# The turned attention result in the bank of dots and masks; first minimum behind a block of values in halves, its exponential in halves too, one per bank

## The diff under test

1. `fold_o` writes to bank 7 and no longer to bank 6, and `store_x` reads it there. The values wait for the copy `o_stored` only; `fold_o` waits for the earlier reading, and for the masks or their copy.
2. On DVE `store_x` moves from ahead of the second minimum of a head to behind the copy `store_right(n, 5)`. On TensorE the turn of the mask moves from ahead of step 5 to behind the first step of the next head; it and the dots wait for `store_x`.
3. Of tiles 0 and 3 of each head the minimum is taken bank by bank, the first as soon as its half of the scores is there, and a third reduction joins the two. The exponential is taken as two of 128x384, each with its own row sum; scores and turns that need one bank alone wait for its half.

```diff
+        def dotting(n):
+            return n % 2 == 0 and n // 2 + 2 < UNITS_M
+        def masking(n):
+            return n % 2 == 1 and n // 2 + 2 < UNITS_M
 # ACT, exponent
+                if t % R == 0:
+                    if n < 2:
+                        act.wait_ge(eps_set, 2)
+                    for hf, done in ((0, half_exp_ready), (1, exp_ready)):
+                        nc.scalar.activation(prob[t % 2][:, R * hf:R * hf + R, :].rearrange("p j c -> p (j c)"),
+                                             ps[:, 2 * (t % 2) + hf, 0:HALF], ACT.Exp,
+                                             bias=row_min[:, col:col + 1], scale=-1.0,
+                                             accum_out=row_sum[:, col, 2 * hf:2 * hf + 1]).then_inc(done, 1)
+                    return
 # DVE, minimum
+                if t % R == 0:
+                    done = 2 * n + t // R
+                    dve.wait_ge(half_scored, done + 1)
+                    nc.vector.tensor_reduce(half_rows[:, 0:1], ps[:, 2 * (t % 2), 0:HALF], axis=AX.X,
+                                            op=ALU.min).then_inc(half_min_ready, 1)
+                    dve.wait_ge(score_ready, g + 1)
+                    nc.vector.tensor_reduce(half_rows[:, 1:2], ps[:, 2 * (t % 2) + 1, 0:HALF], axis=AX.X,
+                                            op=ALU.min).then_inc(half_min_ready, 1)
+                    dve.wait_ge(half_min_ready, 2 * done + 2)
+                    nc.vector.tensor_reduce(row_min[:, col:col + 1], half_rows[:, :], axis=AX.X,
+                                            op=ALU.min).then_inc(min_ready, 1)
+                    return
 # DVE, head
                 step(n, s, 4)
+                minimum(m, 1 - s, 1)
+                store_right(n, 5)
                 if n:
                     store_x(n - 1)
-                minimum(m, 1 - s, 1)
-                store_right(n, 5)
                 minimum(m, 1 - s, 2)
 # TensorE, scores
-                if g >= 2:
-                    pe.wait_ge(exp_ready, g - 1)
                 for hf in range(2):
+                    if g >= 2:
+                        if hf == 0 and (g - 2) % R == 0:
+                            pe.wait_ge(half_exp_ready, (g - 2) // R + 1)
+                        else:
+                            pe.wait_ge(exp_ready, g - 1)
...
+                    if t % R == 0 and hf == 0:
+                        last.then_inc(half_scored, 1)
 # TensorE, turn
-                pe.wait_ge(exp_ready, g + 1)
+                if hf == 0 and t % R == 0:
+                    pe.wait_ge(half_exp_ready, g // R + 1)
+                else:
+                    pe.wait_ge(exp_ready, g + 1)
 # TensorE, values
                     if n:
-                        pe.wait_ge(x_stored, AHEAD + n)
+                        pe.wait_ge(o_stored, n)
 # TensorE, fold_o
                 pe.wait_ge(o_stored, n + 1)
+                if n:
+                    pe.wait_ge(x_stored, AHEAD + n)
+                if dotting(n):
+                    pe.wait_ge(mask_ready, 2 * (n // 2 + 2) + 2)
+                if masking(n):
+                    pe.wait_ge(mask_stored, n // 2 + 3)
                 for r in range(R):
-                    last = nc.tensor.transpose(ps[:, O_BANK, r * P:(r + 1) * P], o_s[:, r * P:(r + 1) * P], ident)
+                    last = nc.tensor.transpose(ps[:, FOLD_BANK, r * P:(r + 1) * P], o_s[:, r * P:(r + 1) * P],
+                                               ident)
 # TensorE, head
                 step(n, s, 4)
                 if n:
                     fold_o(n - 1)
-                if n % 2 and u < UNITS_M:
-                    turn_mask(u)
                 step(n, s, 5)
                 step(nxt, 1 - s, 0)
-                if n % 2 == 0 and u < UNITS_M:
+                if masking(n):
+                    pe.wait_ge(x_stored, AHEAD + n)
+                    turn_mask(u)
+                if dotting(n):
+                    if n:
+                        pe.wait_ge(x_stored, AHEAD + n)
                     dots(u)
                 values(n, VALUES_AT[0][1])
```

More of the change, by code:

```diff
@@ L119, in build @@
         row_min = sb(att, "row_min", [2 * NT])
-        row_sum = sb(att, "row_sum", [2 * NT, 2])
+        row_sum = sb(att, "row_sum", [2 * NT, 3])
+        half_rows = sb(att, "half_rows", [2])
         den = sb(att, "den", [2, R])
@@ L190, in build @@
         cen_turned = sem("cen_turned")
-        score_ready = sem("score_ready")
+        score_ready, half_scored = sem("score_ready"), sem("half_scored")
         turn_ready = sem("turn_ready")
@@ L196, in build @@
         mask_turned = sem("mask_turned")
-        min_ready = sem("min_ready")
+        min_ready, half_min_ready = sem("min_ready"), sem("half_min_ready")
         right_stored = sem("right_stored")
@@ L211, in build @@
         cen_dup, cen_built = sem("cen_dup"), sem("cen_built")
-        exp_ready = sem("exp_ready")
+        exp_ready, half_exp_ready = sem("exp_ready"), sem("half_exp_ready")
         left_stored = sem("left_stored")
@@ L310, in z_count @@
             return ZS * b + Z_ORDER[b].index(m) + 1
-        O_BANK = 6
+        O_BANK, FOLD_BANK = 6, 7
+        def dotting(n):
+            return n % 2 == 0 and n // 2 + 2 < UNITS_M
+        def masking(n):
+            return n % 2 == 1 and n // 2 + 2 < UNITS_M
         ZS = 2 * KC + 1
@@ L491, in _ @@
             nc.gpsimd.memset(row_sum[:, :, 1], SUM_EPS).then_inc(eps_set, 1)
+            nc.gpsimd.memset(row_sum[:, :, 2], 0.0).then_inc(eps_set, 1)
             def high(dst, src):
@@ L976, in denominator @@
                 rows = slice(6 * s + R * a, 6 * s + R * a + R)
-                dve.wait_ge(eps_set, 1)
+                dve.wait_ge(eps_set, 2)
                 nc.vector.tensor_reduce(den[:, a, :], row_sum[:, rows, :], axis=AX.X,
@@ L990, in store_x @@
                 nc.vector.tensor_tensor(x[:, s, :, at:at + D].rearrange("p (a r) d -> p a r d", a=2),
-                                        ps[:, O_BANK, 0:HALF].rearrange("p (r a d) -> p a r d", r=R, a=2),
+                                        ps[:, FOLD_BANK, 0:HALF].rearrange("p (r a d) -> p a r d", r=R, a=2),
                                         rden[:, s, :, :].unsqueeze(3).broadcast_to([P, 2, R, D]),
@@ L1011, in head @@
                 u = n // 2 + 2
-                dotting, masking = n % 2 == 0 and u < UNITS_M, n % 2 == 1 and u < UNITS_M
                 step(n, s, 4)
+                minimum(m, 1 - s, 1)
+                store_right(n, 5)
                 if n:
                     store_x(n - 1)
-                minimum(m, 1 - s, 1)
-                store_right(n, 5)
                 minimum(m, 1 - s, 2)
@@ L1024, in head @@
                 store_right(m, 1)
-                if dotting:
+                if dotting(n):
                     largest_dot(u)
```

## The program it belongs to

```python
# B, H, S, D = 2, 8, 768, 64; 16 clusters
q_assign = argmax(einsum('bhsd,hcd->bhsc', q_n, c_n))      # q_n, k_n, c_n: rows of length 1
k_assign = argmax(einsum('bhsd,hcd->bhsc', k_n, c_n))
mask = q_assign[:, :, :, None] == k_assign[:, :, None, :]
scores = where(mask, q @ k.T / sqrt(D), -1e9)
attn = exp(scores - max(scores))
attn = attn / (sum(attn) + 1e-9)
x = attn @ v                                               # to (B, S, H * D)
u = x + real(fft(fft(x, axis=1), axis=2))
u = u + relu(layer_norm(u) @ w_ch1) @ w_ch2
h = relu(u @ w_in)
out = (h * sigmoid(conv3(h))) @ w_out
```

## The kernel as it stood

| | |
|---|---|
| median of three runs | 691.3 us (690.43 to 691.5) |
| the profiled execution's own time | 691.09 us |
| its span | 688.9 us |
| mean granted clock of TensorE | 0.993 of full speed |
| TensorE busy | 679.2 us (99% of the span) |
| DVE busy | 331.9 us (48%) |
| ACT busy | 272.4 us (40%) |
| row minimum, 128x768, L906 on DVE | 96 times, 955 ns each |
| exponential, 128x768, L687 on ACT | 96 times, 902 ns each |
| left copy, 128x384, L698 on ACT | 96 times, 487 ns each |
| right copy, 128x384, L914 on DVE | 96 times, 548 ns each |
| reading of the folded result, 128x384, L990 on DVE | 0.55 us |
| sum of 128x6 to 128x3, L978 on DVE | 0.15 us |

### Profiler output for the unedited kernel

How to read it: one execution, slowest core, us unless ns; L and a number is a source line. 1 busy time by engine, 2 the same in 40 slices (tenths; PEclk the granted TensorE clock), 3 DMA queues, 4 the chain that set the end, 5 groups by cost and what they waited for, 6 DMA issues and landing times.

```text
span 688.9 us, 9621 instructions
## 1 busy us (share of the span) xinstructions
PE 679.2 (99%) x3666; PEld 552.9 (80%) x3666; DVE 331.9 (48%) x598; ACT 272.4 (40%) x522; POOL 232.1 (34%) x252
## 2 busy tenths in 40 slices
PE   8899999999999999999999999999999999999998
PEld 7677776777767789888888888888888899988886
DVE  4876786767867639733113211141111589944300
ACT  4766667666667622111111111121111387734411
POOL 5645869648584050788300000000150160000000
PEclk7999999999999999999999999999999999999999
DMA  5454445425543200333100000010130520000111
GB/s 179 134 139 98 126 123 130 113 74 123 139 131 98 70 1 32 90 109 108 30 1 0 1 1 0 1 62 0 50 134 1 183 62 1 1 31 16 47 46 47
DMA packets 26493, 47.03 MB, mean 68 GB/s; under 512 B 3792, under 2 KB 10832, under 8 KB 26448
## 3 DMA queue, kind: packets, MB, share of 16 engines
q1 hardware_dynamic: 23392, 38.08, 19.7%
q0 software_dynamic: 2912, 7.95, 3.7%
q10 hardware_dynamic: 144, 0.39, 0.2%
HBM read 35.98 MB, written 3.15 MB: 57 GB/s over the span
## 4 chain that ended last, share of the span: by engine, by line
PE 94%; DVE 4%; ACT 1%; issue 0%; POOL 0%; DVEq 0%; POOLq 0%
PE ps L1568 19%; PE ps L1534 19%; PE ps L1630 10%; PE ps L1337 10%; PE ps L1323 9%; PE ps L1616 9%; PE ps L1312 6%; PE ps L1313 5%; PE ps L1414 2%; PE ps L1267 1%; PE ps L1384 1%; PE ps L1346 1%; PE ps L1469 1%; PE ps L1284 0%; DVE xt_l L1197 0%; PE ps L1553 0%
## 5 line engine op out<-in xcount | busy, mean ns | idle before, releaser
L1145 DVE SCALAR_TENSOR_TENSOR hid_l<-ps,hid_h 128x512 fp32r<-128x512 f32 x48 | 33.2, 692 | 197.4 <-ACT hid_h L800 197.4
L906 DVE TENSOR_REDUCE row_min<-ps 128x1 f32<-128x768 f32 x96 | 91.6, 955 | 58.7 <-PE ps L1313 57.8
L800 ACT ACTIVATE hid_h<-ps 128x512 fp32r<-128x512 f32 x48 | 28.7, 598 | 223.7 <-PE ps L1534 223.7
L687 ACT ACTIVATE prob<-ps,row_min 128x768 f32<-128x768 f32 x96 | 86.6, 902 | 17.7 <-DVE row_min L906 16.7
L1323 PE MATMUL ps<-cst,prob 128*128 128x128 f32 x576 | 83.1, 274 | 0.7 <-DVE pt L914 0.6
L1312 PE MATMUL ps<-k,q 80*128 80x384 f32 x192 | 75.2, 392 | 1.1 <-ACT prob L687 0.8
L1568 PE MATMUL ps<-w_h,hid_h 128*128 128x512 f32 x192 | 76.2, 397 | 0.0
L1323 PEld LDWEIGHTS ps<-cst,prob 128*128 128x128 f32 x576 | 68.3, 141 | 9.7 <-issue 4.6
L1568 PE MATMUL ps<-w_h,hid_l 128*128 128x512 f32 x192 | 75.6, 394 | 0.0
L1568 PE MATMUL ps<-w_l,hid_h 128*128 128x512 f32 x192 | 74.7, 389 | 0.0
L1337 PE MATMUL ps<-pt,v_n 128*64 128x384 f32 x384 | 68.8, 494 | 0.0
(11 more groups left out here) (175 smaller groups left out, 1370.0 us busy)
## 6 DMA issues: line engine op xcount, KB each, us to landing
w_raw<-in_moe_w_ch SPq DMA_DIRECT2D x24, 256.0 KB, 2.6
raw_d<-in_q SPq DMA_DIRECT2D x8, 384.0 KB, 3.4
v_n<-in_v SPq DMA_DIRECT2D x16, 192.0 KB, 2.5
out<-out_s SPq DMA_DIRECT2D x12, 256.0 KB, 2.0
raw_qk<-in_k SPq DMA_DIRECT2D x15, 192.0 KB, 3.3
raw_qk<-in_q SPq DMA_DIRECT2D x15, 192.0 KB, 3.6
q<-q SPq DMA_DIRECT2D x15, 192.0 KB, 3.1
k<-k SPq DMA_DIRECT2D x15, 192.0 KB, 3.8
```

Of the source, the lines that this page charges most:

```text
L687: nc.scalar.activation(prob[t % 2][:, :, :].rearrange("p (h j) c -> p h (j c)", h=2), ps[:, 2 * (t % 2):2 * (t % 2) + 2, 0:HALF], ACT.Exp, ...
L906: nc.vector.tensor_reduce(row_min[:, col:col + 1], ps[:, 2 * (t % 2):2 * (t % 2) + 2, 0:HALF], axis=AX.XY, op=ALU.min).then_inc(min_ready, 1)
```

## A guess before measuring

TensorE, busy 99% of the span, bounds the kernel, so only short attention gaps can be won: 8 heads at 0.18 us and 7 at 0.2 give 2.8, cut to 2.1 off 691.3; predicted 689.2 us, range 686.5 to 693.0.

## Timing with the edit

New time over old: 0.9969, so close to no change.

The changed kernel takes 688.72 us where the kernel before took 690.54 us (medians of 20 runs each on the same chip); the ratio is 0.9969, 95% interval 0.996 to 0.9978, so about 2.1 us (690.54 x 0.0031) are gone; the medians themselves lie 1.8 us apart. One of the changed kernel's 20 runs took 2357.48 us and is left out of the ratio.

What follows compares the result with a forecast made beforehand.

Steps and rivals of the forecast that it cites:

- The gap of 0.28 us closes: TensorE's wait for the exponential behind a head's first block of values: half exponentials would end before TensorE is free, closing 0.28 us.
- The left copy slips behind a second read; 0.13 us of the 0.28 stay: Same place: a second accumulator read of 0.19 us delays ACT's left copy past its need; 0.13 us expected to stay.
- The first half exponential takes 0.49 us: On ACT, same place: the first half exponential takes 0.49 us and ends with its read near 137.6, before TensorE's 137.8.
- Moving the reading of the folded result behind a copy gains 0.11 us: On DVE, the 0.55 us reading ahead of a minimum moves behind the copy, which then ends 0.11 us earlier.
- The new wait ahead of the dots: TensorE's dots now wait for the moved reading; claimed to just about hide, no size given.
- Another 0.1 us from DVE behind values, in the same heads: Behind values, DVE gains another 0.1 us in the heads where the reading moves behind the copy.
- The mask's move gains 0.05 us: Moving the mask's turn on TensorE trades an earlier step for a wait on the reading: 0.05 us per head.
- The sum: Whole kernel: 8 heads at 0.18 us and 7 at 0.2 us give 2.8 us gained.
- The cut from 2.8 to 2.1 us: Whole kernel: some of the 2.8 us would be eaten by unseen waits, leaving 2.1 us off 691.3.
- The other side: Extra read and reduction in 32 split tiles cost TensorE about 0.15 us each, 4.5 us, giving 695.8 us; slower 0.17.

## Looking back

### Why the prediction was right, and which of its steps missed

A head has six tiles of 128 queries; a tile is two halves of 384 keys, one bank each. A step of TensorE computes the scores of the tile two ahead and turns (transposes) the exponentials of the current one, the left half and then the right half. DVE takes the minimum of each row and copies the right half of what was turned; ACT takes the exponential and copies the left half. A half can only be turned when the copy of that half of the tile before has emptied its bank. Twice a head TensorE multiplies by the values; their result is turned back and read by DVE, here called the reading. Ahead of the first of these blocks, the odd heads have the dots with the cluster centres and the even heads the turn of a mask. Heads and tiles are counted by the scores that a step begins with; "the attention stretch" is the time from the first scores of head 2 to those of the last tile of head 15, 193.33 us in the trace before and 190.85 us after.

The main cause of the 2.1 us is the splitting in halves: with minimum and exponential of tiles 0 and 3 in halves alone the kernel took 688.0 us against 690.89 us (0.9956), with banks and order changed alone 690.95 us (0.9994). Its largest part lies ahead of tile 5's scores in nine heads, a step that went from 1.66 to 1.37 us. Two waits in a row stood there: 0.10 us in the turns for DVE's right copy, which stood behind a whole minimum, and 0.20 us in the scores for the exponential of tile 3. Of the second, 0.12 us come back in the next step. The minimum's halves carry more than the exponential's: beside the changed banks and order they took 1.44 us off the stretch (192.98 to 191.54 us), the exponential's 0.79 us (192.98 to 192.19 us).

- **"The gap of 0.28 us closes": right in size, half right in cause.** It closed by 0.29 us. The forecast took it for one wait, for the exponential; 0.10 us of it were the wait for the right copy. So both halves were needed: with the minimum alone in halves the step took 1.57 us and the scores waited for the exponential as long as before (idle 0.19 us), with the exponential alone in halves it took 1.47 us and the turns still waited for the copy. By their times the kernel with only the minimum in halves (0.9957) can't be told from the changed one (0.9969). The forecast had two reductions of 0.55 us and a third of 0.15 us end 0.1 us earlier than one of 0.96 us; the exponential did start 0.10 us earlier in the kernel with only the minimum in halves.
- **"The left copy slips behind a second read; 0.13 us of the 0.28 stay": the size was near (0.17 us), the mechanism was there but small.** The 0.13 us were meant as gain: with 0.05 us for the mask they make the 0.18 us per head of its sum. So 0.15 us were charged to the left copy. What is given back, 0.12 us, comes from two waits. The scores of the second bank wait for the second half exponential, 0.07 to 0.08 us, gone when its row sum was dropped; the forecast put this one at nothing. And the turns wait for ACT's left copy, 0.04 us: their first weight load starts 0.11 us behind the copy's end in all eight heads. The forecast's step left out a third limiter as well, DVE's right copy, which had its slack from the very wait that was to close: the weight load behind it started 0.28 to 0.29 us behind its end before and 0.12 us behind it after, as close as any load that waits for it. So with both reads dropped, ACT and its left copy came 0.2 us earlier, and the step kept 3.73 us, 0.08 us more than the 3.65 us of before.
- **"The first half exponential takes 0.49 us": too short, and made good by luck.** I took the copy's time; it takes 0.57 to 0.58 us. But its read overlaps it by 0.1 us where the forecast put one behind the other, so both together end 0.66 us behind their start (134.86 to 135.52), against 0.68 us forecast. The two halves with their reads occupy ACT for 1.12 us (134.86 to 135.98) where the whole one occupied 0.89 us (137.04 to 137.93). The Trainium skill, ScalarE: Activation LUTs, section What ACT_TABLE_LOAD costs, has an activation with a 128x1 bias operand cost about 93 ns more than one with constants; the trace agrees (0.57 us with the row minimum as bias, 0.49 us for the copy of the same size).
- **"Moving the reading of the folded result behind a copy gains 0.11 us" in the head with dots: right in size, not the only way to it.** The stretch from tile 2 to 3 there shrank by 0.10 us; but it shrank as much with the reading in its old place and only the halves made, since the minimum of tile 0 then ends 0.1 us earlier. The two are not to be added. The new wait ahead of the dots hides, as forecast: their first weight load is idle for 0.17 us in both kernels.
- **"Another 0.1 us from DVE behind values, in the same heads": right.** The step from tile 5 on is 0.09 us shorter in five heads of the stretch, 3.82 to 3.73 us, and the gain vanished with the minimum whole again. It is the same wait of the turns for the right copy: their fourth weight load starts 0.12 us behind the copy's end before and after, and the copy comes 0.1 us earlier.
- **"The mask's move gains 0.05 us": wrong in sign.** The steps of tiles 0 to 3 take 7.21 us in place of 7.15, in six heads, since the mask's turn now waits for the reading (ended 130.34, turn begun 130.39).
- **The sum** had 8 heads at 0.18 us and 7 at 0.2 us, 2.8 us. The trace has nine gains of 0.29 us with eight losses of 0.12 us behind them, five gains of 0.19 us, three of 0.09 us and six losses of 0.07 us: 2.5 us. The cut from 2.8 to 2.1 us had no row behind it, and that it met the 2.1 us of the ratio (1.5 to 2.8 by its interval) is luck; the misses were of 0.1 us each and of both signs.
- **The other side**, 0.15 us lost in each of 32 split tiles (which makes 4.8 us, not the 4.5 us written), did not come: ACT's 0.23 us more per tile cost TensorE 0.12 us, in eight places; elsewhere no step grew by it.

### What to carry to other kernels

The idle time noted ahead of the scores showed only the last of two waits. The earlier one hid inside the turns, whose merged record was 0.92 us long in place of 0.83, and a third of the gap was its doing. Compare a step with the same step where nothing is waited for (1.37 us in the odd heads): the difference holds all its waits.

When three engines pass a tile around, a wait that one of them closes had been giving another its slack: ask for the next limiter at the same spot, here DVE's copy behind a whole minimum, before counting the whole gap. Splitting a reduction and the activation behind it by bank pays where the first part can start on data that is ready while the consumer waits; the price is a fixed part per piece, here 0.23 us of ACT per tile, which showed in TensorE's steps only where TensorE waited for ACT. Two edits that each relieve the same queue by 0.1 us are worth 0.1 us together, so time them apart: here the moved reading and mask are worth nothing that can be measured beside the halves, and in the trace cost 0.5 us of the attention stretch (190.85 us against 190.32 us with the halves alone), 0.4 us of it by the mask's wait.

### What the runs showed of the hardware

An accumulator read that is recorded as 0.19 to 0.20 us holds ACT for only about 0.1 us: two half exponentials with reads start 0.57 us apart (134.86, 135.43) and 0.48 us apart with both reads dropped, and behind the second the copy starts 0.55 us later with the read (135.98) and 0.46 us without (138.07 to 138.53). The read overlaps both neighbours.

How long a waiting weight load starts behind what it waits for went with the load and not with the engine waited for. The loads of the exponentials' turns start 0.11 to 0.12 us behind the end of the record of a copy, of ACT's left one (136.58 behind 136.47) as of DVE's right one (135.97 behind 135.85). Those of the scores start 0.05 us behind the end of an exponential's record or its read (136.60 behind 136.55, 138.69 behind 138.64), and those of the mask's turn 0.05 us behind the end of a DVE reading (130.39 behind 130.34). The runs leave open why. Such differences decide which of two copies is the last to be waited for when both end within 0.1 us.
